# Expert-filling search rounds with two TensorE visits instead of three

## What was changed

A round has two TensorE visits: `count`, and a product of all ones with `part_at`, which holds each partition's counts by expert (less half of their range) at its own digit and zero elsewhere, so that all counts stand on all partitions. VectorE takes the maximum over experts, compares it with the capacity, and adds up the digit. The bases stand in `round_at`, written by GpSimd at the end of the attention stage. The visits, VectorE's order of work, the turning of the gathered rows (one step later) and `leave_full` are placed anew. In the attention stage the rows of the exponents are loaded in two halves per chunk, each with its own semaphore. The first search keeps its way of counting.

```diff
-        "steps_of": sb("steps_of", [P, len(STEPS), 16]), "start_at": sb("start_at", [P, 3]),
+        "steps_of": sb("steps_of", [P, len(STEPS), 16]), "round_at": sb("round_at", [P, ROUNDS, 16]), "most": sb("most", [P, 16]),
         "sel": sb("sel", [P, TILES]), "was_full": sb("was_full", [P, E]),
-        "full": sb("full", [P, 15], BF16), "own": sb("own", [GI, GJ]), "fold": sb("fold", [GI, 16], F32R),
+        "full": sb("full", [P, 15], BF16), "own": sb("own", [GI, GJ]), "fold": sb("fold", [GI, 16]),
...
-        def load_rows(c):
+        def load_rows(c, b0, b1):
             for i, slot, at in ((0, arow, 0), (1, mrow, 3)):
                 src = parts[i].rearrange("(h z) k s -> z k h s", z=2)
                 for z in range(2):
-                    sp.dma_start(slot[z * HALF + at:z * HALF + at + 3, :, :, :].rearrange("k b h t -> k (b h) t"), src[z, :, :, bass.ds(c * P, P)]
-                                 ).then_inc(sm["row_in"], 16)
+                    sp.dma_start(slot[z * HALF + at:z * HALF + at + 3, b0:b1, :, :].rearrange("k b h t -> k (b h) t"),
+                                 src[z, :, b0 * HH:b1 * HH, bass.ds(c * P, P)]).then_inc(row_in[b0 // 2], 16)
...
                         sp.dma_start(toks[b][:, 0:TOK], tok[c, b, :, 0:TOK]).then_inc(tok_in[b], 16)
                         sp.wait_ge(sm["parts_out"], 32)
                         sp.wait_ge(sm["zeroed"], 3 * B)
-                        load_rows(0)
+                        load_rows(0, 0, 2)
+                        load_rows(0, 2, B)
                     else:
                         sp.dma_start(toks[b][:, 0:TOK], tok[c, b, :, 0:TOK]).then_inc(tok_in[b], 16)
                 else:
+                    if b % 2 == 0:
+                        sp.wait_ge(sm["e_ready"], u - B + 2)
+                        load_rows(c, b, b + 2)
                     sp.wait_ge(sm["o_ready"], u - B + 1)
                     sp.dma_start(toks[b][:, 0:TOK], tok[bass.ds(c, 1), b, :, 0:TOK].rearrange("c t n -> (c t) n")).then_inc(tok_in[b], 16)
-                    if b == 1:
-                        sp.wait_ge(sm["e_ready"], c * B)
-                        load_rows(c)
...
+        pool.memset(fixed["most"][:, 15:], ABOVE).then_inc(sm["made"], 1)
+        for r, (lv, s, first_digit, _) in enumerate(DIGITS):
+            pool.memset(fixed["round_at"][:, r, 0:15], float(s)).then_inc(sm["made"], 1)
+            if first_digit:
+                pool.memset(fixed["round_at"][:, r, 15:], BASES[lv]).then_inc(sm["made"], 1)
...
-            pe.wait_ge(sm["row_in"], 64 * (c + 1))
+            pe.wait_ge(row_in[b // 2], 64 * (c + 1))
...
+HALF_PART = NG * P / 2
...
-    part_cnt = sb("part_cnt", [GI, E], F32R)
-    any_full = sb("any_full", [P, 15])
+    part_cnt = sb("part_cnt", [GI, E])
+    part_at = sb("part_at", [GI, 15, E], BF16)
+    any_full = sb("any_full", [P, 16])
     free = sb("free", [P, TILES])
...
+    psM = psT[:, P:P + 15 * E]
...
         def gather_counts(p, r):
 
             pe.wait_ge(sm["parts_ready"], (p - 1) * ROUNDS + r + 1)
-            pe.matmul(psN16[0:E, :], part_cnt[:, :], fold[:, :], start=True, stop=True).then_inc(sm["counted"], 1)
-
-        def spread(p, r):
-
-            pe.wait_ge(sm["full_ready"], p * ROUNDS + r + 1)
+            pe.matmul(psM, ones[:, :], part_at[:, :, :].rearrange("p i e -> p (i e)"), start=True, stop=True
+                      ).then_inc(sm["counted"], 1)
+
+        def spread(r):
+
+            pe.wait_ge(sm["full_ready"], r + 1)
             pe.matmul(psF, ones[:, :], full[:, :], start=True, stop=True).then_inc(sm["spread"], 1)
...
-                up_at = {2: {4: c(0)}, 3: {2: f(0), 6: s(0)}, 4: {4: f(1)}, 5: {5: f(2)}, 6: {0: c(3), 6: f(3)}, 7: {6: c(4)}}
-                down_at = {0: {6: c(1)}, 1: {0: s(1), 7: c(2)}, 2: {1: s(2)}, 3: {2: s(3)}, 4: {4: f(4)}}
-                ends_at = {0: s(4), 8: c(5), 14: f(5), 18: s(5)}
-                pair_at = {0: {4: c(6), 12: f(6)}, 1: {0: s(6), 12: c(7)}, 2: {9: c(8), 15: f(8)},
-                           3: {3: c(9), 9: f(9), 13: s(9)}, 4: {2: f(10), 7: s(10)}}
-                project_at = {0: {3: f(7), 7: s(7)}, 1: {3: s(8)}, 2: {5: c(10)}, 3: {4: lambda: total(p)}}
+                up_at = {2: {4: c(0)}, 3: {4: b(0)}, 4: {6: b(1)}, 5: {0: c(2)}, 6: {2: c(3)}}
+                down_at = {0: {6: c(1)}, 2: {0: b(2)}, 3: {2: b(3)}, 4: {0: c(4)}}
+                ends_at = {0: b(4), 10: c(5), 18: b(5)}
+                pair_at = {0: {5: c(6)}, 1: {1: b(6)}, 2: {11: c(8)}, 3: {9: c(9)}, 4: {3: c(10), 11: b(10)},
+                           5: {10: lambda: total(p)}, 6: {0: lambda: ranks(p)}}
+                project_at = {0: {0: c(7), 8: b(7)}, 1: {7: b(8)}, 2: {1: b(9)}}
+            elif beside:
+                pair_at = {6: {0: lambda: ranks(p)}}
             if beside:
-                pair_at |= {5: {10: lambda: ranks(p)}, 7: {4: lambda: slots(p, 2), 13: lambda: slots(p, 3)}}
-                project_at |= {5: {0: lambda: slots(p, 0), 4: lambda: slots(p, 1)}}
+                pair_at |= {7: {2: lambda: slots(p, 0), 11: lambda: slots(p, 1)}, 8: {4: lambda: slots(p, 3)}}
+                project_at |= {6: {4: lambda: slots(p, 2)}}
...
                     pair(k, g + 1, pair_at.get(g + 1, {}))
+                    if beside and 8 <= g < 8 + T:
+                        turn_tile(k + 1, g - 8)
                 elif beside:
 
                     pe.wait_ge(sm["x1_ready"], T * (k + 2))
                     up(k + 1, 0)
                     up(k + 1, 1)
                 project(k, g, project_at.get(g, {}))
-                if beside and 7 <= g < 7 + T:
-                    turn_tile(k + 1, g - 7)
...
+                if beside and g == 8 + T:
+                    columns(k + 1, T - 1)
                 ab_high(g)
+                if beside and 9 <= g < 8 + T:
+                    columns(k + 1, g - 9)
                 if beside and 8 <= g < 8 + T:
-                    columns(k + 1, g - 8)
-                if beside and 7 <= g < 7 + T:
-                    widen(k + 1, g - 7)
+                    widen(k + 1, g - 8)
...
-                                     scalar=start_at[:, lv:lv + 1] if first_digit else base[r % 2][:, :],
+                                     scalar=round_at[:, r, 15:],
...
             dve.wait_ge(sm["grouped"], (p - 1) * ROUNDS + r + 1)
             step(dve.tensor_tensor(own_cnt[:, :, :].rearrange("p e j -> p j e"), psG.rearrange("p (j e) -> p j e", j=GJ),
                                    own[:, :].unsqueeze(2).broadcast_to([GI, GJ, E]), ALU.mult))
-            with nc.allow_low_precision(reason="whole numbers up to NG * P = 384"):
-                dve.tensor_reduce(part_cnt[:, :], own_cnt[:, :, :], AX.X, ALU.add).then_inc(sm["parts_ready"], 1)
-
-        def is_full(p, r):
-            dve.wait_ge(sm["counted"], p * ROUNDS + r + 1)
+            step(dve.tensor_reduce(part_cnt[:, :], own_cnt[:, :, :], AX.X, ALU.add))
+            dve.scalar_tensor_tensor(out=part_at[:, :, :], in0=part_cnt[:, :].unsqueeze(1).broadcast_to([GI, 15, E]), scalar=HALF_PART,
+                                     in1=fold[:, 0:15].unsqueeze(2).broadcast_to([GI, 15, E]), op0=ALU.subtract, op1=ALU.mult
+                                     ).then_inc(sm["parts_ready"], 1)
+
+        def is_full(r):
+            dve.wait_ge(sm["counted"], r + 1)
             dve.tensor_scalar(full[0:E, :], psN[0:E, :], CAP - 0.5, float(DIGITS[r][1]), ALU.is_ge, ALU.mult
                               ).then_inc(sm["full_ready"], 1)
 
         def narrow(p, r):
 
-            lv, s, first_digit, last_digit = DIGITS[r]
-            b = base[1 - r % 2][:, :]
-            dve.wait_ge(sm["spread"], p * ROUNDS + r + 1)
-            step(dve.tensor_scalar(any_full[:, :], psF, float(s), start_at[:, lv:lv + 1] if first_digit else base[r % 2][:, :],
-                                   ALU.min, ALU.add, accum_out=b))
+            lv, s, _, last_digit = DIGITS[r]
+            b = found_at[:, lv:lv + 1] if last_digit else round_at[:, r + 1, 15:]
+            if isinstance(p, int) and p == 0:
+                dve.wait_ge(sm["spread"], r + 1)
+                step(dve.tensor_scalar(any_full[:, 0:15], psF, float(s), round_at[:, r, 15:], ALU.min, ALU.add, accum_out=b))
+            else:
+                dve.wait_ge(sm["counted"], p * ROUNDS + r + 1)
+                step(dve.tensor_reduce(most[:, 0:15], psM.rearrange("p (i e) -> p i e", e=E), AX.X, ALU.max))
+                step(dve.scalar_tensor_tensor(out=any_full[:, :], in0=most[:, :], scalar=CAP - 0.5 - GJ * HALF_PART, in1=round_at[:, r, :],
+                                              op0=ALU.is_ge, op1=ALU.mult, accum_out=b))
...
-        def leave_out():
+        def leave_full():
 
             step(dve.tensor_copy(was_full[:, :], now_full[:, :]))
             step(dve.tensor_scalar(room[:, :], now_full[:, :], -1.0, 1.0, ALU.mult, ALU.add))
             step(dve.tensor_scalar(pen[:, :], now_full[:, :], GONE, None, ALU.mult))
+
+        def leave_out():
```

(132 more changed lines are left out.)

## What the kernel has to compute

```python
logits = x @ w_gate                       # 3072 x 8
order = np.argsort(-logits.flatten())
for idx in order:                         # greedy: highest logit first
    tok, e = idx // E, idx % E
    if assigned[tok] >= 0 or counts[e] >= cap:   # cap = 3072 // 8
        continue
    assigned[tok] = e
    counts[e] += 1
for e in range(E):
    mask = assigned == e
    out[mask] = np.maximum(x[mask] @ w1[e], 0) @ w2[e]
# then: (out @ w_a) * (out @ w_b) @ w_out
```

## Baseline

| what | value |
|---|---|
| time, median of 3 runs | 871.92 us (871.45 to 873.85) |
| profiled execution: its own time | 872.49 us |
| profiled execution: span | 870.7 us |
| TensorE matmul busy | 782.3 us (90%) |
| VectorE busy | 600.4 us (69%) |
| ScalarE busy | 288.2 us (33%) |
| chain that ended last | TensorE 59%, VectorE 13% |
| one `tally` product on VectorE, 64 elements a partition | 280 ns |

### Its profile

How to read it: one execution, slowest core, us unless ns; L and a number is a source line. 1 busy time by engine, 2 the same in 40 slices (tenths; PEclk the granted TensorE clock), 3 DMA queues, 4 the chain that set the end, 5 groups by cost and what they waited for, 6 DMA issues and landing times.

```text
span 870.7 us, 16474 instructions
## 1 busy us (share of the span) xinstructions
PE 782.3 (90%) x5794; PEld 729.4 (84%) x5794; DVE 600.4 (69%) x1776; ACT 288.2 (33%) x522; POOL 147.0 (17%) x186
## 2 busy tenths in 40 slices
PE   0899999632799999999999999999999999999995
PEld 0889999531688988998898899989988999999994
DVE  7668888888678776786678677767766783463321
ACT  4324444402332522252234224322422342253221
POOL 6646666201000110001011001100110100011001
PEclk9999999855899999999999999999999999999997
DMA  4867778304103300220041004002300220120000
GB/s 110 239 189 215 206 209 252 112 0 145 57 23 90 90 24 2 72 86 23 0 122 57 0 21 135 23 0 67 89 23 0 88 75 29 53 90 24 1 2 23
DMA packets 51625, 66.63 MB, mean 77 GB/s; under 512 B 6377, under 2 KB 42233, under 8 KB 51577
## 3 DMA queue, kind: packets, MB, share of 16 engines
q1 hardware_dynamic: 37352, 50.31, 19.3%
q10 hardware_dynamic: 11856, 7.87, 3.2%
q0 software_dynamic: 2368, 7.88, 2.7%
HBM read 57.88 MB, written 8.16 MB: 76 GB/s over the span
## 4 chain that ended last, share of the span: by engine, by line
PE 59%; DVE 13%; DMA 3%; ACT 3%; issue 2%; POOL 1%; DVEq 0%; ACTq 0%; POOLq 0%
PE acc L893 22%; PE psB L893 17%; PE psA L893 17%; DMA xg<-xs_dram,idx_g 3%; DVE ab L1435 1%; DVE w_lo L1355 1%; DVE w_lo L1351 1%; DVE cmp L1190 1%; DVE ab_lo L1440 1%; PE psT L985 1%; ACT a_sb L1166 1%; DVE w_hi L1353 1%; ACT w_hi L1095 1%; ACT w_hi L1096 1%; PE psT L1004 1%
## 5 line engine op out<-in xcount | busy, mean ns | idle before, releaser
L893 PE MATMUL psA<-x_hi,wa 128*128 128x384 f32 x480 | 135.6, 345 | 0.0
L893 PE MATMUL psB<-x_hi,wb 128*128 128x384 f32 x480 | 133.8, 342 | 0.0
L1166 ACT COPY a_sb<-psA 128x384 f32<-128x384 f32 x96 | 46.0, 480 | 171.3 <-PE psB L893 170.9
L893 PE MATMUL acc<-wo_hi,ab_hi 128*128 128x320 f32 x288 | 91.8, 319 | 10.1 <-DVE ab_lo L1440 10.1
L1435 DVE TENSOR_TENSOR ab<-a_sb,psB 128x384 f32<-128x384 f32 x96 | 53.1, 553 | 68.2 <-ACT a_sb L1166 67.1
L893 PE MATMUL psA<-x_lo,wa 128*128 128x384 f32 x288 | 99.1, 344 | 0.0
L861 POOL DMA_INDIRECT xg<-xs_dram,idx_g x24 | 24.8, 1033 | 433.3 <-DVE idx_g L1345 428.4
L893 PE MATMUL psB<-x_lo,wb 128*128 128x384 f32 x288 | 97.5, 339 | 0.0
L893 PE MATMUL acc<-wo_lo,ab_hi 128*128 128x320 f32 x288 | 90.4, 314 | 0.0
L893 PE MATMUL acc<-wo_hi,ab_lo 128*128 128x320 f32 x288 | 89.4, 310 | 0.0
L893 PEld LDWEIGHTS psB<-x_hi,wb 128*128 128x128 f32 x480 | 86.8, 188 | 0.9
(11 more groups left out here) (260 smaller groups left out, 1736.8 us busy)
## 6 DMA issues: line engine op xcount, KB each, us to landing
w_raw<-in_w_dram SPq DMA_DIRECT2D x32, 320.0 KB, 3.4
w_raw<-in_w_dram SPq DMA_DIRECT2D x32, 256.0 KB, 3.0
toks<-in_tok_dram SPq DMA_DIRECT2D x24, 324.0 KB, 4.0
qks<-in_qk_dram SPq DMA_DIRECT2D x48, 160.0 KB
w_raw<-in_w_dram SPq DMA_DIRECT2D x64, 64.0 KB, 3.0
gate<-in_tok_dram SPq DMA_DIRECT2D x6, 640.0 KB, 5.5
xs_dram<-y ACTq DMA_DIRECT2D x24, 160.0 KB, 3.8
qst<-in_qk_dram ACTq DMA_DIRECT2D x48, 60.0 KB
```

The lines of the kernel that those rows point to most:

```text
L893: last = pe.matmul(ps, w, x, start=start, stop=stop)
L1166: act.copy(a_sb[g % 2][:, :], psA[g % 2][:, 0:CAP]).then_inc(sm["a_copied"], 1)
```

## Timing with the edit

New time over old: 0.9741, so faster.

| | before | after |
|---|---|---|
| median | 872.88 us (871.45 to 874.78) | 849.70 us (847.79 to 850.96) |
| ratio, 95% interval | | 0.9741 (0.9718 to 0.9765) |
| span of the profiled execution | 870.7 us | 849.2 us |
| start of turn 0 (first `up` product) | 218.96 us | 213.99 us |
| turns 0 to 7, from the first product of one to that of the next, us | 88.4, 80.8, 81.1, 80.9, 80.8, 80.8, 74.9, 74.0 | 84.7, 78.3, 79.1, 78.1, 78.7, 78.2, 74.1, 73.9 |

The kernel is 22.6 us faster by the ratio, and 866.0 us was forecast. The two profiles split their 21.5 us: 5.0 us lie ahead of turn 0 and 16.5 us in the turns: 3.7 us in turn 0, 2 to 2.7 us in each of turns 1 to 5, 1.0 us in the last two. The turn lengths are distances between starts of matmuls in the trace; that of turn 7 ends with the start of TensorE's last large product.

A forecast was written before the change was run, and what follows sets the result against it. TensorE was taken to set the end in the expert stages. Savings of 4.3 to 7.5 us (visits), 1 us (holes) and 1 us (rows), less 1 to 2 us of waits, gave about 6 us: 866.0 us, range 862.0 to 870.5 us.

The forecast's parts named there:

- the rounds' visits: Search rounds, 11 rounds and 6 turns: one small-matmul visit fewer on TensorE saves 0.065 to 0.11 us a round, 4.3 to 7.5 us.
- small holes: Search rounds: fewer round trips between engines remove small holes on TensorE, about 0.2 us a turn, 1 us in all.
- the rows: Attention stage: the split row load lets the first exponents start earlier, 1 us of the 3.3 us wait.
- TensorE's waits for ab_lo: Expert stages: these waits, 10.1 us already, may grow by 1 to 2 us.
- VectorE's added work: Search rounds: two operations more and one less, 4 to 5 us a turn, which VectorE's 20 us of free time can hold.
- the wider visit that stays: Search rounds on TensorE: 120 columns in place of 15 cost at most 0.047 us more.
- The danger named: Expert stages: late turning and longer rounds make TensorE wait 1.5 us in each of seven turns; kernel takes 875 us.

## Review

### Why the forecast was too small

The change made the kernel 22.6 us faster (ratio 0.9741), by three parts. In the kernel before, the split and earlier row load alone gave 4.9 us. The new order of the last third of a turn alone, with three visits a round, gave 8 us: there the rows gathered for the next turn are turned one step later, and VectorE works out the low parts of the pair products (ab_lo, which the projections on TensorE read) ahead of work for the next turn. Two visits a round in place of three, on top of both, gave 8.6 to 9.6 us. The forecast was 6 us: 4.3 to 7.5 us for the rounds' visits, 1 us for small holes, 1 us for the rows, less 1 to 2 us for VectorE.

- **The forecast took TensorE's waits for ab_lo as given and let them grow by 1 to 2 us. This is the step that failed most.** They fell from 10.1 to 1.0 us. In the kernel before, one ab_lo stood behind an operation that itself waited for ScalarE, another behind 2.1 us of low parts of the next weights, which nobody needed yet. The new order alone took 8.0 us out of the turns. The diff showed those lines moving; the forecast asked how much work VectorE had, and not which operation TensorE waited for and what stood ahead of it in the queue.
- **VectorE's added work was priced at 1 to 2 us of waits, and is nearly free.** VectorE was indeed busy about 6 us more in 73 us. A further 0.23 us operation in each of 66 rounds, 15 us of its time, cost only 1.1 us. That term was of the wrong size, and the idea behind it (it costs nothing until a matmul waits) was right.
- **The visits were priced from the starts of the large matmuls around one, and this was right in size.** 0.11 us for the old visit with 16 columns is what all eleven of a turn show. The forecast charged the wider visit that stays up to 0.047 us for its 120 columns; they cost nothing: an extra visit a round took 858.3 us for the kernel with 15 columns and 858.0 us with 120. In a round 0.112 and 0.130 us go, and 0.128 us comes: 0.114 us net and 7.5 us in 66 rounds, the top of what was forecast (by the forecast's own 0.11 us it would be 7.3). The rest of the 8.6 us by the turns is small holes, forecast at 1 us: one spreading and one counting visit of each turn, which took 0.39 and 0.33 us in place of 0.13 and 0.19, no longer do.
- **The row load was to give 1 of the 3.3 us that TensorE waited for the first exponents. It gave 4.9 us: the wait was read at the wrong place, and what came behind it was left out.** It stood at the second chunk. The fifth exponents started 9.0 us behind the fourth, and 5.5 us after the change. The sixth started 7.2 us behind the fifth, and then 5.5 us: behind the wait TensorE's granted clock had fallen from 1.00 to 0.50 (2.4 to 1.2 GHz) for 3.4 us. Against this stand 0.7 us lost ahead of the third exponents, but their distance to the second goes from 6.0 to 7.4 us between profiles, with either row load. Asking earlier for the first half is what did it: with both halves asked for at the old place the kernel took 873.3 us, no gain (ratio 1.0017). The list of waits has no times of day, and one window over it would have shown where the wait was.
- **The danger named (the late turning and longer rounds make TensorE wait 1.5 us in each of seven turns) was real but small, and its counterpart was missed.** TensorE does wait for the low part of the rows ahead of the next turn, 0.2 to 1.1 us a turn, 3.4 us in all. With the late turning and three visits a round no such wait over 0.15 us shows in turns 1 to 7: it takes both. But the rounds need the late turning. With two-visit rounds and the tiles turned at their old place the kernel took 875.9 us, slower than before, since the gather of the rows starts 0.9 us later in a turn than before and everything in order behind it waits. About 5 of the 26 us by which it is slower than the kernel after are the clock, which fell to 0.50 behind three of its waits.

The forecast's sum was thus short in nearly every term, and most in the one that it had with the wrong sign.

What stays open: how much of the gain in the median comes by way of the clock. The profiles of both kernels show a granted clock of 1.00 from turn 1 to the last product, so what turns 1 to 7 gained has none of it, and in turn 0 the kernel after had the lower clock for longer (7.7 us, before 4.6 us). But thirteen executions of the kernel before on one chip went from 867.8 us at a mean clock of 0.963 to 874.1 us at 0.956, and the four of the kernel after had 0.960 to 0.962. Why the clock falls behind some waits and not behind others as long is open too, and so is which move within the last third of a turn took away the first of the two waits for ab_lo: only the order at the second was changed by itself (1.9 us of the turns).

### What to carry to other kernels

Where a busy engine waits for another that has time to spare, find the operation it waits for and look at what stands ahead of it in that engine's queue: here moving work that was not yet due brought nearly as much (8.0 us) as the new algorithm (8.6 us). Price a small matmul by the starts of the two large ones behind it, and move any waiting row of the profile to its time of day before crediting a change with it. When a step is made to end later, what follows in fixed order must move with it, or the gain turns into a loss.

### What the runs showed of the hardware

- A matmul with 15 and one with 120 columns, each by itself between large ones, cost the same, 0.12 to 0.13 us by the starts (858.3 and 858.0 us for the kernel with 66 more of them); 0.09 us of it is lost at the second large matmul behind it. Three counting matmuls of 64 columns in a row cost 0.19 us together, where three visits apart would cost 0.38 by this price, an estimate.
- A weight load of 128 columns took 0.10 us in bf16 and 0.19 us in fp32r, and with the second the large matmuls started 0.174 us apart. The Trainium skill (TensorE: Matmul & The Clock Gate, Back-to-back issue gap) says that the spacing in a real stream is set by weight load and matmul together. These rows agree in kind; its figure of about 131 ns for 512 columns isn't met here, where 384 columns take 174 ns.
- A row load is four transfers of 12 KB. Both halves (four transfers of 6 KB each) asked for at the old place kept TensorE waiting 4.4 us, the whole load 1.6 to 3.3 us in three profiles; with the first half asked for two units earlier it did not wait at all.
- TensorE's granted clock fell from 1.00 to 0.50 for 3.4 us behind an idle stretch of 3.3 us in the attention stage, where the next unit took 7.2 us in place of 5.5, and behind three of seven waits of 2.04 us in the run with the tiles turned early, where a turn took 82.8 us in place of 81.2.
- One VectorE product of 320 elements a partition took 0.48 us in one profile and 0.97 us in another of the same attention code, where it ran beside an operation of GpSimd; the attention stage ended 3.3 us later there.
